# Attention and two routed networks: gates stored beside the rows of x, first keys issued by ACT, last addition on DVE

## The chip, the core and the metric

The kernel runs on one core of a Trainium2 chip. A core has five engines that run side by side and meet only at semaphores: PE (TensorE, matmuls and transposes), DVE (VectorE), ACT (ScalarE), POOL (GpSimd) and SP (SyncE, which here only issues DMAs). Transfers run on 16 DMA engines, whoever issues them; SP and ACT have a hardware queue each, POOL's is filled by software and is the one that can gather and scatter rows by index.

The metric is the time of one execution in device microseconds, as a median over runs. One execution was taken by the hardware profiler, and all rows below are of that one.

## The reference

Three stages, on arrays of 32-bit floats. B, H, S, D = 4, 8, 576, 64; N = B·S = 2304 rows of C = H·D = 512 columns; E = 8 experts with F = 1024 hidden columns.

```
attention, for each b and h:
    local = softmax(causal(q kT / 8)) v
    phi(x) = (x if x > 0 else exp(x) - 1) + 1
    memory = (phi(q) M_prev) / (phi(q) z_prev + 1e-6)
    out = sigmoid(beta_h) * memory + (1 - sigmoid(beta_h)) * local
x = out as rows (b, s) of 512 columns (h, d)

first routed network:
    rows with x . w_skip > 0 only, the others stay as they are
    logits = x w_gate;  e = argmax(logits);  gate = softmax(logits)[e]
    x = x + gate * (relu(x w1[e]) w2[e])

second routed network:
    logits = (x/|x|) . (emb_e/|emb_e|) / tau;  e = argmax;  gate = softmax(logits)[e]
    out = gate * (relu(x w1[e]) w2[e])
```

## The kernel before

**Attention** runs over 16 pairs of heads. PE turns q and k of a pair (L1164), multiplies them into scores (L1183, L1203), turns the probabilities (L1217), multiplies with v (L1244) and with the memory (L1255) and turns the output back (L1265). DVE takes maxima (L910) and scales the parts (L882, L891), ACT exponentiates (L708) and copies (L684). POOL adds the local and the memory part into the tile `x` (`add_pair`, L571); the last of these additions stands between attention and the router. SP issues all loads of heads, one DMA per head and a third for the last 64 rows of both (`load_heads`, L445 and L447); ACT issues the small loads at its start (L660 to L665). `x` stays in SBUF, 20 tiles of 128 rows (4 batches of 5 tiles, the fifth half empty), and SP also stores it to `x_mid` in DRAM (L480).

**The router** (L1299 to L1343) turns x and multiplies it with the router's columns `wr`. **The routing** is done once for each network (the loop over l = 0, 1 in DVE's code, L944 to L1091). DVE finds each row's expert, sums the exponentials (`ss`, L1012), counts rows for each expert (L1017 to L1024) and computes for each row its place: a unit (`in_unit`) and a row in the unit (`row_hot`). Each expert gets whole units of 64 rows in the first network, of 128 in the second. PE then *sorts* by matmuls of one-hot tables: L1361 gives the row numbers (`ids`, L1053 and L1054).

The gate of a row is 1 / (ss + 1e-9) (L1048, L1049), since the largest exponential is 1. It goes through a second sorting: POOL splits it into three bfloat16 parts (`split_gates`, L589 to L595), DVE multiplies the one-hot table with each (L1062), PE sorts them (L1366), and DVE adds the three parts up (L1083 to L1086).

**The units.** POOL gathers a unit's rows from `x_mid` into `xrow` by an indirect DMA (L599), PE turns them (`turn_unit`, L1371), ACT copies them, PE multiplies with w1 (L1424 small, L1400 full), ACT applies relu, PE multiplies with w2 (L1445, L1413), and DVE applies the gate of the unit: `this_gate` is copied out of `gates` (L1107, L1136), the result is written to `yrow`, and POOL scatters it (L604), in the first network back to `x_mid`, in the second to the output. The first network also adds the old row (`xres`) and writes each unit's products for the second router to `lg_mid` (the other use of L604). At the end of the first network SP loads `lg_mid` (L505), and the second routing begins. There are 10 small units and 22 full ones.

**What sets the order.** Every engine runs its own list in the order of the code, with semaphore waits. Weights are loaded by SP into four buffers (L431, L432); the load for expert e+4 is issued when expert e is done, and the eight DMAs for the last of them stand in SP's queue while the second routing runs. The first gather of a network waits for `ids_ready` (L617), the first unit's transposes for it (L1377).

## Time and profile before

| | us |
|---|---|
| median of 3 runs | 767.27 |
| lowest and highest | 765.07, 767.53 |
| the profiled execution | 762.0 |
| its span, from the first to the last recorded work | 760.0 |
| PE busy | 682.1 (90%) |
| DVE busy | 255.3 (34%) |
| ACT busy | 261.9 (34%) |
| POOL busy | 144.3 (19%) |
| mean granted clock of PE | 0.95 of full |

Attention lies at 0 to 246 us, router and first routing at 246 to 289, the small units at 289 to 400, the second routing at 400 to 429 and the full units at 429 to 750. A busy share is a mean over these parts; which engine sets the time in a part is read from the waits there. In the rows, an instruction's line is a line of the kernel before, `out<-in` are its tiles, and the brackets behind an entry give the idle time of its engine before it and what ended it. `issue` means that nothing recorded was waited for. `PEclk` is the granted share of PE's clock: 1.00 is 2.4 GHz and 0.50 is 1.2 GHz.

### The profile page before, as it was taken

Reading aid. Unit: us, or ns where it says so; the run is one execution under the profiler, and the core shown is the slowest. Engines: PE = TensorE matmul, PEld = TensorE weight load, DVE = VectorE, ACT = ScalarE, POOL = GpSimd, SP = SyncE. Lnnn points to the kernel's source line nnn. Section 1 sums busy time; section 2 is a strip of 40 time slices with the busy share of each in tenths; the row PEclk is TensorE's granted clock in tenths of the full one; section 3 lists DMA queues with packets and bytes.
Section 4 is the critical chain, followed back from the end, with each engine's and each line's share of the span. In section 5 each row is a group of like instructions: output and inputs, shape, how many; then the busy total and the mean of one; then the engine's idle time right before and its main releaser. Section 6 shows DMA issues by size and latency. Waiting matters only on the chain.

```text
span 760.0 us, 13858 instructions
## 1 busy us (share of the span) xinstructions
PE 682.1 (90%) x5014; PEld 484.5 (64%) x5015; DVE 255.3 (34%) x730; ACT 261.9 (34%) x713; POOL 144.3 (19%) x149
## 2 busy tenths in 40 slices
PE   4999999999998939977971699999999999999993
PEld 2667666666665626645641666776776776776771
DVE  4566766766765682212225301000000100100100
ACT  3776676666764372222331011111111111111110
POOL 3222222122121011322230111111111111111111
PEclk9999999999999959989995699999999999999998
DMA  6356476466330703899667110100288601011000
GB/s 126 85 161 169 112 207 167 118 194 170 86 95 10 256 1 88 322 375 357 232 232 225 31 36 33 41 28 28 84 316 323 239 28 34 22 41 35 27 28 13
DMA packets 103769, 98.29 MB, mean 129 GB/s; under 512 B 71416, under 2 KB 76552, under 8 KB 103728
## 3 DMA queue, kind: packets, MB, share of 16 engines
q1 hardware_dynamic: 97168, 87.15, 35.7%
q0 software_dynamic: 5152, 10.56, 4.5%
q8 instruction: 25, 0.41, 0.2%
q10 hardware_dynamic: 1408, 0.04, 0.1%
q14 instruction: 16, 0.13, 0.1%
HBM read 89.79 MB, written 12.44 MB: 135 GB/s over the span
## 4 chain that ended last, share of the span: by engine, by line
PE 80%; DMA 7%; DVE 5%; ACT 3%; issue 3%; POOL 0%; SPq 0%; DVEq 0%; POOLq 0%; ACTq 0%
PE out_ps L1413 19%; PE pS L1400 16%; PE out_ps L1244 7%; PE ring L1217 6%; PE pS L1183 6%; PE ring L1400 5%; DMA x_mid<-pT,this_ids 3%; PE out_ps L1445 3%; PE pS L1203 2%; PE ring L1255 2%; PE ring L1371 2%; DMA probs<-x_mid,next_ids 2%; PE ring L1164 1%; PE pS L1424 1%; PE ring L1265 1%
## 5 line engine op out<-in xcount | busy, mean ns | idle before, releaser
L1413 PE MATMUL out_ps<-w,probs 128*128 128x512 f32 x352 | 154.7, 592 | 0.0
L1400 PEld LDWEIGHTS pS<-probs,w 128*128 128x128 f32 x1056 | 122.7, 194 | 11.6 <-issue 10.1
L1400 PE MATMUL pS<-probs,w 128*128 128x128 f32 x1056 | 122.9, 277 | 1.2 <-ACT probs L758 1.2
L1413 PEld LDWEIGHTS out_ps<-w,probs 128*128 128x128 f32 x352 | 65.2, 190 | 73.7 <-issue 73.7
L794 ACT ACTIVATE probs<-pS 128x256 f32<-128x256 f32 x66 | 25.4, 384 | 235.1 <-PE pS L1400 235.1
L684 ACT COPY pT<-ring 128x384 f32<-128x384 f32 (+2 forms) x128 | 58.1, 494 | 71.3 <-PE ring L1217 70.5
L1140 DVE TENSOR_SCALAR pT<-out_ps,this_gate 128x512 f32<-128x512 f32 x22 | 16.5, 751 | 190.4 <-PE out_ps L1413 190.4
L599 POOL DMA_INDIRECT probs<-x_mid,next_ids x34 | 35.6, 1048 | 185.8 <-PE ring L1371 137.6
L708 ACT ACTIVATE probs<-pS,nmax 128x128 f32<-128x128 f32 (+3 forms) x128 | 66.3, 533 | 3.8 <-DVE nmax L910 2.7
L910 DVE TENSOR_REDUCE nmax<-pS 128x2 f32<-128x256 f32 (+1 forms) x64 | 51.3, 822 | 45.1 <-PE pS L1191 35.0
L1244 PE MATMUL out_ps<-pT,w 128*64 128x128 f32 (+3 forms) x896 | 60.6, 271 | 0.8 <-DVE w L901 0.8
L1217 PE MATMUL ring<-ident,probs 128*128 128x128 f32 (+1 forms) x400 | 58.7, 277 | 0.5 <-ACT w L690 0.5
L1244 PEld LDWEIGHTS out_ps<-pT,w 128*64 128x64 f32 (+1 forms) x896 | 43.4, 136 | 12.8 <-issue 5.4
L604 POOL DMA_INDIRECT out_dram<-pT,this_ids x22 | 22.3, 1013 | 148.7 <-issue 121.7
L571 POOL TENSOR_TENSOR x<-t_both 128x640 f32<-128x640 f32 x16 | 30.4, 1899 | 102.4 <-DVE t_both L891 102.4
L1183 PE MATMUL pS<-w 64*128 64x128 f32 (+3 forms) x256 | 49.0, 481 | 0.7 <-DVE w L828 0.7
L1217 PEld LDWEIGHTS ring<-ident,probs 128*128 128x128 f32 (+1 forms) x400 | 42.8, 140 | 8.4 <-ACT probs L708 7.2
L1400 PE MATMUL ring<-probs,w 128*128 128x128 f32 x352 | 42.9, 275 | 0.0
L581 POOL TENSOR_SCALAR rphi<-w 128x576 f32<-128x576 f32 x16 | 26.4, 1648 | 80.8 <-ACT w L690 75.8
L1400 PEld LDWEIGHTS ring<-probs,w 128*128 128x128 f32 x352 | 41.1, 192 | 0.0
L1445 PE MATMUL out_ps<-w,probs 128*64 128x512 f32 x160 | 38.3, 622 | 0.0
L1136 DVE COPY this_gate<-gates 128x1 f32 x22 | 3.4, 154 | 102.7 <-DMA out_dram<-pT,this_ids 102.7
(231 smaller groups left out, 779.0 us busy)
## 6 DMA issues: line engine op xcount, KB each, us to landing
w<-in_moe_w_dram SPq DMA_DIRECT2D x128, 512.0 KB, 7.0
x_mid<-x SPq DMA_DIRECT2D x8, 640.0 KB, 4.3
w<-in_q_dram SPq DMA_DIRECT2D x32, 128.0 KB, 2.5
w<-in_k_dram SPq DMA_DIRECT2D x32, 128.0 KB, 2.5
w<-in_v_dram SPq DMA_DIRECT2D x32, 128.0 KB, 2.5
probs<-x_mid,next_ids POOLq DMA_INDIRECT x34, 3.3
w<-in_q_dram SPq DMA_DIRECT2D x16, 32.0 KB, 2.6
w<-in_k_dram SPq DMA_DIRECT2D x16, 32.0 KB, 2.5
```

Of the source, the lines that this page charges most:

```text
L571: pool.tensor_tensor(x[:, b * NT:(b + 1) * NT, g * 2 * D:(g + 1) * 2 * D].rearrange("p i (h d) -> p i h d", h=2), t_loc, t_mem, ALU.add).t ...
L581: pool.tensor_scalar(rphi[:, :], qT[p % 2], 0.0, None, ALU.max).then_inc(relu_made, 1)
L599: pool.indirect_dma_start(out=xrow[0:UNIT[l], :], out_offset=None, in_=x_mid[:, :], in_offset=bass.IndirectOffsetOnAxis(ap=which, axis=0), ...
L684: nc.scalar.copy(pT[0:r, (p * NS + t) % 2, at:at + width], bank("prob", p, (t, j))[0:r, 0:width]).then_inc(pkept, 1)
L708: nc.scalar.activation(probs[:, at:at + KW[i]], src, ACT.Exp, bias=nmax[:, p % 2, i, h:h + 1], accum_out=den[:, p % 2, i, h:h + 1]).then_i ...
L910: last = nc.vector.tensor_reduce(nmax[:, p % 2, i, :], score_ps[s % 2][:, :, n * P:n * P + KW[i]], X, ALU.max, negate=True)
L1183: nc.tensor.matmul(dst[:, h, n * P:n * P + KW[i]], qT[p % 2][d, i * P:(i + 1) * P], kT[p % 2][d, 0:KW[i]], start=n == 0, stop=False)
L1217: last = nc.tensor.transpose(dst[0:r, n * P:(n + 1) * P], probs[:, at:at + r], ident[:, :])
L1244: last = nc.tensor.matmul(dst, raw[p % 2][2][0:k, kb, d], src[0:k, at:at + n], start=kb == 0, stop=kb == i)
L1400: last = nc.tensor.matmul(h_ps[f // 2][:, f % 2 * U:(f % 2 + 1) * U], w1_sb[n][:, c, f * P:(f + 1) * P], xT[:, c, :], start=c == 0, stop=c ...
L1413: last = nc.tensor.matmul(y_ps[:, :], hT[:, f, :], w2_sb[n][:, f, :], start=f == 0, stop=f == FC - 1)
L1445: last = nc.tensor.matmul(y_ps[a * M:(a + 1) * M, :], hT0[:, f, a * M:(a + 1) * M], w2_sb[n][:, a * (FC // 2) + f, :], start=f == 0, stop= ...
```

## The change

**Gates in the rows.** `x_mid` gets two more columns for each row (RW = 514). Each gate is written there, with a zero beside it, by one DMA of SP for each routing, and every gather brings a row with its gate. The second sorting goes: POOL's split, DVE's three products, PE's twenty matmuls, DVE's three additions. The reciprocal moves ahead of the counting. The first gather of each network now waits for the store of the gates too. In the first network the gate is read out of `xres` directly; in the second it is copied out of `xrow` into `gates1` (two columns, for this unit and the next).

```diff
-    x_mid = nc.dram_tensor("x_mid", (NP2, C), fp32)
+    x_mid = nc.dram_tensor("x_mid", (NP2, RW), fp32)
...
-        xrow = pr[:, 0:C]
-        xT = pr[:, C:C + KC * U].rearrange("p (c n) -> p c n", c=KC)
+        xrow = pr[:, 0:RW]
+        xT = pr[:, RW:RW + KC * U].rearrange("p (c n) -> p c n", c=KC)
...
+            def store_gates(l):
+
+                sp.wait_ge(r_summed[l], 1)
+                sp.dma_start(x_mid.rearrange("(j p) c -> p j c", p=P)[:, :, C:C + 2], gate_pairs[:, :, :]).then_inc(gates_stored, 16)
+
             for l in range(2):
+                if l:
+                    total = sp.value_load(tab[0][0:1, E:E + 1], min_val=E, max_val=MAXUS[0] - 1)
+                    sp.wait_ge(y_stored[0], total * 16)
+                    take_waits(sp)
+                store_gates(l)
                 sp.wait_ge(tab_ready[l], 1)
...
-                split_gates(l)
...
+                pool.wait_ge(gates_stored, 16 * (l + 1))
                 pool.wait_ge(ids_ready[l], 1)
                 gather_rows(l, ids[l][0:UNIT[l], 1:2])
...
                 rlink(nc.vector.tensor_reduce(ss[:, :], le[:, :, :], X, ALU.add))
+                rlink(nc.vector.tensor_scalar(ss[:, :], ss[:, :], 1e-9, None, ALU.add))
+                nc.vector.reciprocal(gate_pairs[:, :, 0], ss[:, :]).then_inc(r_summed[l], 1)
...
-                for k in range(3):
-                    ins = nc.vector.tensor_tensor(gate_hot[l][:, :, k, :], in_unit[l],
-                                                  g_part[:, k, :].unsqueeze(2).to_broadcast([P, J, MAXUS[l]]), ALU.mult)
-                ins.then_inc(gates_hot[l], 1)
...
-                for j in range(J):
-                    last = nc.tensor.matmul(gate_ps[l], row_hot[l][:, j, :], gate_hot[l][:, j, :, :], start=j == 0, stop=j == J - 1)
-                last.then_inc(gates_sorted[l], 1)
...
-                        nc.vector.tensor_copy(this_gate[half, :], gates[0][half, ds(u, 1)])
...
-                        nc.vector.scalar_tensor_tensor(yrow[half, :], y_high, this_gate[half, :], xres[half, :],
+                        nc.vector.scalar_tensor_tensor(yrow[half, :], y_high, xres[half, C:C + 1], xres[half, 0:C],
                                                        ALU.mult, ALU.add).then_inc(y_kept[0], 1)
...
-                        nc.vector.tensor_copy(this_gate[:, :], gates[1][:, ds(u, 1)])
+                        dve.wait_ge(next_set[1], u + 2)
+                        nc.vector.tensor_copy(this_gate[:, :], gates1[:, 0:1]).then_inc(gate_moved, 1)
+                        dve.wait_ge(gate_moved, u + 1)
+                        nc.vector.tensor_copy(gates1[:, 0:1], gates1[:, 1:2])
...
                         dve.wait_ge(xrow_loaded[1], (u + 3) * 16)
+                        nc.vector.tensor_copy(gates1[:, 1:2], xrow[:, C:C + 1])
```

**First keys on ACT.** ACT issues the three loads of the first k, then beta and tau, for which it now waits alone (`beta_loaded`). SP issues the first q and goes on with the next pair; the router's small loads follow load_qk(2), behind a wait for POOL's memset of `wr`. POOL counts `consts_made` up once after the causal masks, and PE starts on that.

```diff
-            load_qk(0)
+            load_heads(0, 0, q_v, qk_loaded[0])
...
             load_qk(2)
+            sp.wait_ge(wr_cleared, 1)
+            sp.dma_start(wr[:, :, 0:E], moe_w_gate.rearrange("(c p) e -> p c e", p=P)).then_inc(small_loads, 16)
+            for c in range(KC):
+                sp.dma_start(wr[:, c, E:E + 1], moe_w_skip[c * P:(c + 1) * P].unsqueeze(1)).then_inc(small_loads, 16)
+            sp.dma_start(emb[:, :], moe2_expert_emb).then_inc(small_loads, 16)
...
+            pool.sem_inc(consts_made, 1)
...
+            load_two_heads(act, 0, 1, k_v, qk_loaded[0])
+            act.dma_start(betab[:, :], beta.partition_broadcast(P)).then_inc(beta_loaded, 16)
+            act.dma_start(taub[:, 0:1], moe2_tau.partition_broadcast(P)).then_inc(beta_loaded, 16)
...
-            act.wait_ge(small_loads, 16 * SMALL)
+            act.wait_ge(beta_loaded, 32)
```

`load_two_heads` is the old `load_heads` with the queue as an argument. **The last addition** goes from POOL to DVE:

```diff
-            add_pair(NP - 1)
+            pool.wait_ge(added, NP)
             pool.memset(ones, 1.0).then_inc(tables_set, 1)
...
+            dve.wait_ge(added, NP - 1)
+            dve.wait_ge(mem_kept, 2 * NP)
+            dve.wait_ge(loc_kept, 2 * NP)
+            nc.vector.tensor_tensor(x[:, (B - 1) * NT:B * NT, C - 2 * D:C].rearrange("p i (h d) -> p i h d", h=2),
+                                    t_loc, t_mem, ALU.add).then_inc(added, 1)
```

The order of the instructions at three places follows. Line numbers of the changed kernel are its own.

POOL at the first routing, before: from the memset of `ones` to the first two gathers.

```order
L585 MEMSET probs 128x128
L592 CAST rphi<-ss 128x20 [waits r_summed0]
L594 TENSOR_TENSOR rphi<-ss,rphi 128x20 [waits pool_chain]
L592 CAST rphi<-rphi 128x20 [waits pool_chain]
L594 TENSOR_TENSOR rphi<-rphi 128x20 [waits pool_chain]
L592 CAST rphi<-rphi 128x20 [waits pool_chain]
L599 DMA probs<-x_mid,ids 64x512 [waits pool_chain,ids_ready0,x_stored]
L623 DMA lg_mid<-lg 128x20x9 [waits r_squared,lg2_made]
L599 DMA probs<-x_mid,next_ids 64x512 [waits x_copied,next_set0,x_turned0]
```

POOL at the first routing, in the changed kernel:

```order
L593 TENSOR_TENSOR x<-t_both 128x5x128 [waits loc_kept,mem_kept] x2
L607 MEMSET probs 128x128 [waits added]
L611 DMA probs<-x_mid,ids 64x514 [waits ids_ready0,gates_stored,x_stored]
L635 DMA lg_mid<-lg 128x20x9 [waits r_squared,lg2_made]
L611 DMA probs<-x_mid,next_ids 64x514 [waits x_copied,next_set0,x_turned0]
```

The five operations of the split are gone, and the first gather waits for `gates_stored` in place of the chain of the split.

SP at its start, before: the loads of the first two pairs.

```order
L445 DMA w<-in_q_dram 128x4x64 x2
L447 DMA w<-in_q_dram 64x2x64
L445 DMA w<-in_k_dram 128x4x64 x2
L447 DMA w<-in_k_dram 64x2x64
L445 DMA w<-in_q_dram 128x4x64 x2
L447 DMA w<-in_q_dram 64x2x64
L445 DMA w<-in_k_dram 128x4x64 x2
L447 DMA w<-in_k_dram 64x2x64
```

ACT and then SP at their start, in the changed kernel:

```order
L442 DMA w<-in_k_dram 128x4x64 x2
L444 DMA w<-in_k_dram 64x2x64
L673 DMA betab<-in_beta_dram 128x8
L674 DMA taub<-in_moe_tau_dram 128x1
L698 ACT_TABLE_LOAD
L698 COPY w<-ring 128x512 [waits turned]
```

```order
L442 DMA w<-in_q_dram 128x4x64 x2
L444 DMA w<-in_q_dram 64x2x64
L442 DMA w<-in_q_dram 128x4x64 x2
L444 DMA w<-in_q_dram 64x2x64
L442 DMA w<-in_k_dram 128x4x64 x2
L444 DMA w<-in_k_dram 64x2x64
```

The first k stands on ACT's queue, and SP's second pair has moved up behind the first q.

SP at the second routing, before: the last weight loads issued in the first network, then the wait for the table.

```order
L431 DMA w<-in_moe_w_dram 128x1024
L432 DMA w<-in_moe_w_dram 128x2x512
L519 TENSOR_LOAD tab [waits tab_ready1]
L519 ISA x2
L431 DMA w<-in_moe_w_dram 128x1024 [waits y_done1]
```

SP there, in the changed kernel:

```order
L432 DMA w<-in_moe_w_dram 128x1024
L433 DMA w<-in_moe_w_dram 128x2x512
L527 TENSOR_LOAD tab
L527 ISA x2
L528 REGISTER_ALU
L523 DMA x_mid<-gate_pairs 128x20x2 [waits y_stored0,r_summed1]
L538 TENSOR_LOAD tab [waits tab_ready1]
L538 ISA x2
```

The second store of the gates stands behind the weight loads of the last buffer and ahead of the wait for the table.

## Rows read from the trace of the kernel before

**Rows 1.** The page, its chain of waits by line, whole span.

```profile
PE out_ps L1413 19%; PE pS L1400 16%; PE out_ps L1244 7%; PE ring L1217 6%; PE pS L1183 6%; PE ring L1400 5%; DMA x_mid<-pT,this_ids 3%; PE out_ps L1445 3%; PE pS L1203 2%; PE ring L1255 2%; PE ring L1371 2%; DMA probs<-x_mid,next_ids 2%; PE ring L1164 1%; PE pS L1424 1%; PE ring L1265 1%
```

**Rows 2.** Chain of waits, start to 16 us: start us, us, what.

```profile
0.82 0.44 SPq L445
...
2.64 0.59 SPq L445
...
3.82 4.51 DMA w<-in_k_dram
...
8.46 1.95 PE ring L1164 x8
```

**Rows 3.** Stretches: length; busy us of PE, PEld, DVE, ACT, POOL; PEclk, DMA share, GB/s.

```profile
3.00:4.00 1.00, 0.00 (x0) 0.00 (x0) 0.00 (x0) 0.00 (x0) 0.79 (x4) 1.00 0.56 113
7.00:8.00 1.00, 0.00 (x0) 0.00 (x0) 0.00 (x0) 0.00 (x0) 0.00 (x0) 1.00 1.34 181
```

**Rows 4.** Timeline, end of attention: start us, us, engine, line, what [idle <-releaser].

```profile
243.98 0.89 DVE L891 TENSOR_TENSOR t_both<-ring,c_loc 128x512 f32<-128x512 f32 x2 [0.75 <-PE ring L1265]
245.01 1.53 POOL L571 TENSOR_TENSOR x<-t_both 128x640 f32<-128x640 f32 x1 [6.95 <-DVE t_both L891]
...
246.60 0.41 PE L1328 MATMUL pS<-ident,emb 8*128 8x8 f32 x4 [2.55 <-POOL x L571]
```

**Rows 5.** Timeline, end of the first routing and its first unit.

```profile
279.19 0.17 DVE L1048 TENSOR_SCALAR ss<-ss 128x20 f32<-128x20 f32 x1
279.39 0.28 DVE L1049 RECIPROCAL ss<-ss 128x20 f32<-128x20 f32 x1
...
279.88 0.19 DVE L1054 TENSOR_TENSOR ids<-probs,pS 64x45 uint32<-64x45 f32 x1
...
282.17 1.22 POOL L599 DMA_INDIRECT probs<-x_mid,ids  x1 [1.09 <-ACT ring L725]
...
283.40 1.39 POOL L623 DMA_DIRECT2D lg_mid<-lg  x1
285.25 0.14 DVE L1076 COPY next_ids<-ids 128x1 uint32<-128x1 uint32 x1
...
287.79 1.02 PE L1371 MATMUL ring<-ident,probs 128*128 128x128 f32 x4
...
289.27 3.67 PE L1424 MATMUL pS<-w,probs 128*64 128x256 f32 x32 [0.46 <-ACT probs L758]
```

**Rows 6.** Stretches with the granted clock, first and second routing.

```profile
270.00:288.00 18.00, 7.13 (x62) 6.34 (x62) 13.02 (x51) 10.98 (x29) 3.66 (x7) 0.50 0.10 6
431.00:432.00 1.00, 1.00 (x7) 1.00 (x6) 0.00 (x0) 0.00 (x0) 0.00 (x0) 0.53 0.45 180
```

**Rows 7.** Chain of waits, the loop of small units.

```profile
307.86 0.09 DVE this_gate L1107
...
328.94 6.28 DMA probs<-x_mid,next_ids
```

**Rows 8.** Timeline, the second routing.

```profile
411.27 0.31 DVE L1012 TENSOR_REDUCE ss<-rphi 128x20 f32<-128x160 f32 x1
...
420.58 0.18 DVE L1054 TENSOR_TENSOR ids<-gates,pS 128x27 uint32<-128x27 f32 x1
...
422.98 1.24 POOL L599 DMA_INDIRECT probs<-x_mid,ids  x1 [1.14 <-issue]
...
429.00 7.00 PE L1400 MATMUL pS<-probs,w 128*128 128x128 f32 x48 [1.17 <-ACT probs L758]
```

**Rows 9.** Stretches, the DMA share behind the weights and under the 36-byte store.

```profile
418.00:419.00 1.00, 1.00 (x8) 0.65 (x7) 1.00 (x8) 0.00 (x0) 0.00 (x0) 0.50 0.10 37
285.25:287.50 2.25, 2.11 (x19) 2.12 (x20) 0.47 (x3) 0.00 (x0) 0.00 (x0) 0.50 0.71 41
```

**Rows 10.** DMA issues: what, queue, count, KB each, us to landing.

```profile
lg_mid<-lg POOLq DMA_DIRECT2D x1, 90.0 KB, 7.9
lg<-lg_mid SPq DMA_DIRECT2D x1, 90.0 KB, 3.4
```

96 lines of the change are left out of this document (39 added, 57 removed).

## The prediction

> **What bounds the kernel now.** I read the page first. The largest pieces of its chain of waits are PE's matmuls of the second feed-forward network (L1413 and L1400) and of attention (L1244, L1217, L1183) [rows 1]. The change touches none of them, so it can only act where the chain leaves PE. I then read the chain in order of time for such places, and the timeline around each. There are five.
>
> (a) The start. The chain goes through SP's issues of the first q and k and through the last k load, which is issued at 3.82 us and takes 4.51, to 8.33; PE's first transposes start at 8.46 [rows 2].
> (b) The end of attention. DVE scales the last values, POOL adds 128x640 in 1.53 us, and only then, at 246.60, PE starts the router [rows 4].
> (c) The first routing. The ids are written at 279.88 + 0.19 = 280.07. POOL splits the gates meanwhile and gathers the first rows at 282.17, 1.09 us after its last operation of the split (281.08). They have landed when DVE copies at 285.25, but PE is still behind the gate sorting L1366, until its transposes of these rows at 287.79 [rows 5].
> (d) The loop of ten small units. Scatters stand on the chain with 3% of the span and gathers with 2% [rows 1]; in order of time these are four scatters and three gathers, the longest gather 6.28 us. Behind each scatter DVE starts with the copy of the gate, L1107 [rows 7].
> (e) The second routing. Ids at 420.58 + 0.18 = 420.76, POOL's gather at 422.98, PE's first unit at 429.00 [rows 8].
>
> **The start.** ACT now issues the three loads of the first k while SP issues q. SP's q pieces begin at 0.82 and its k pieces at 2.64 [rows 2]; if k begins with q, k's last issue moves from 3.82 to about 3.82 - 1.82 = 2.0. Could the transfers eat that? The DMA share is 0.56 at 3 to 4 us and 1.34 at 7 to 8 [rows 3]: early on the engines starve for issues, later they are full. Filling three such half-empty microseconds saves about 1.5 us even if the bytes set the end, and the small loads of the router leave this stretch. The bounds are 0 (the next pair's q is now issued beside k) and 2.2; I take **-1.7**. Beta and tau stay on ACT behind k, and ACT waits for those two alone. The router's small loads go to SP behind load_qk(2) and a wait for POOL's memset of wr; their first reader is the router, 230 us later, and SP's next heads are a pair (14 us) ahead of PE, which hides some 3 us of issues. POOL's constants for PE are announced earlier, so they do not take k's place. From here the chain is PE's, and the pair loop starts sooner by the whole amount.
>
> **The last addition.** DVE adds 128x640. The nearest row is L891: 640 elements, in two instructions, 0.89 us [rows 4]; one instruction I put at 0.8, against POOL's 1.53. Bounds 0 (DVE no faster over two operands of SBUF) and -0.9; I take **-0.75**. DVE is idle there, and what is queued behind the add are the router's copies, which need it anyway. POOL's memset of `ones` follows the add and is needed only after all of PE's transposes.
>
> **The first routing.** Added on the chain: the addition of 1e-9 and the reciprocal move ahead of tmpj and the counts. They start at 279.19 and 279.39, the second takes 0.28 [rows 5]: +0.45 with the hand-over. In their old place they were hidden behind PE's sorting, so nothing comes back for them. Removed: POOL's five small operations. The gather now starts 1.09 after the last of them (281.08 to 282.17); if it starts about as long after the ids, 280.07 + 0.45 + 1.05 = 281.55, 0.6 earlier. The stored gates are no obstacle here: SP issues them at about 271 into an empty queue, and the nearest store, 2560 pieces of 36 bytes, landed 7.9 us after its issue [rows 10], which gives 279. The rows land 3.1 us after the gather starts (285.25 - 282.17), at 284.6, and PE no longer has L1366 in front: its transposes start 3.2 us sooner than 287.79. DVE's L1062, which waited for ACT's squares, goes as well; it stood beside the gather.
>
> The granted clock takes part of it back. It was 0.50, the lower level, from 270 to 288 [rows 6], and then L1424 ran its 32 matmuls in 3.67 us [rows 5] at the full level; L1366 and the transposes had kept PE busy just before. In the second routing PE starts L1400 at 429.00 [rows 8] at the lower level, and the clock is at 0.53 as late as 431 to 432 [rows 6]: 2.9 us, of which half, 1.45, is lost. I charge this to L1424: -3.2 + 1.45 = **-1.75**. Bounds: -3.2 if the clock is back in time, and +0.45 if all of L1424 runs at half its rate (3.67 more).
>
> **The loop of small units.** L1107 goes, 0.09 us on the chain [rows 7], four times: -0.4. The rows grow from 2048 to 2056 bytes and no longer start at multiples of 2048. 0.4% more bytes are nothing; for the starts I put +0.2 over the seven transfers. DVE copies 514 elements for 512. Together **-0.2**; bounds -0.4 and what the slow rival gives. In the large units the gate comes out of the gathered row by up to three copies of one column each, on a DVE that waits most of a unit for PE: nothing, 22 times.
>
> **The second routing.** Again +0.45 on DVE, and the split goes: a gather at 420.76 + 0.45 + 1.05 = 422.25, 0.7 before 422.98. The gate sorting was hidden behind the gather here and brings no more. But the gather now waits for a second gate store, too. SP issues it after the reciprocal, about 0.9 behind L1012's 411.27, at 412.2 [rows 8], behind eight weight loads in its own queue, and these fill the engines until 418.2 (the share is 0.10 in 418 to 419) [rows 9]. Then come 2560 pieces of 8 bytes. The 36-byte store moved its data from 285.25 to 287.5 [rows 9], issued at 283.4, and landed at 291.3, 3.8 us after the data. That gives 418.2 + 2.2 + 3.8 = 424.2 and a gather about 1 us behind: +2.2. The load of the same table by SP took 3.4 us [rows 10], 3.0 without the issue: 421.2, just in time: -0.7. The one row is nearest by direction, the other by queue, so I take the middle, **+0.7**, and keep both ends.
>
> A rule of the Trainium skill bears on this: "DMA: Bandwidth & Descriptors", section "Queues, rings and completion order", says that on each DMA engine the pieces of one issuer are taken in ring order. By that rule the gate store cannot pass the weights; without it the store would land long before the ids, the term would be -0.7 and the sum -5.1. No row here shows a small store behind large loads.
>
> **The sum.** -1.7 - 0.75 - 1.75 - 0.2 + 0.7 = -3.7 us. The profiled execution took 762.0 us (span 760.0), so 758.3. The median of the runs shown is 767.27, 5.3 above it; the sum is carried over: 767.3 - 3.7 = **763.6 us**.
>
> **Rivals.**
> *The first units start cold.* All of L1424 at half rate, +0.45 in place of -1.75: sum -1.5, 765.8, no change that can be measured. For it: PE has no work between its sorting and the transposes to lift the clock. Against it: L1400 was back after 2.9 us.
> *The second gate store is late.* +2.2 in place of +0.7: sum -2.2, 765.1. Against it: SP's load of the table.
> *The start is bound by bytes.* 0 in place of -1.7: sum -2.0, 765.3. For it: the share of 1.34. Against it: the 0.56 before.
> *Rows at odd addresses, the slow side.* x_mid is written and read in rows of a 2056-byte pitch. A gather beside the weights takes 6.28 us [rows 7]; in a quiet stretch it was there 3.1 us after its start (first routing). The 3.2 us between are turns lost to the weights. If odd rows need 40% more turns, each of the seven transfers on the chain costs 1.3 more: +9.1, together +5.4, 772.7. It decides from (3.7 + 2.3) / 7 = 0.9 us per transfer. Against it: each row stays one contiguous piece on both sides.
> The Trainium skill speaks for this side ("DMA: Bandwidth & Descriptors", "How a descriptor splits into AXI transactions"): a piece that does not start at a multiple of 256 bytes needs extra transactions. As an estimate from that page, 2056 bytes make 9 or 10 where 2048 made 8; an eighth to a quarter of 6 us, seven times, is +5 to +10, and the time would be 769 to 774. No row of x_mid has such a start before the change.
>
> **Chances.** The forecast 0.60 (own range 760 to 765); cold units, a late store or no gain at the start 0.28; odd rows 0.12. About 0.3% of this kernel, 2.3 us, can be told from no change: faster is below 765.0. Nearly all of the forecast and a few hundredths of the next case lie there: faster 0.60, same 0.27, slower 0.13. A range of 760.0 to 769.0 leaves out 2 in 10, mostly on the slow side.
>
> **What would show it.** Right: PE's first transposes near 6.8; the router 2.4 us before 246.60; the first gather near 279 and its transposes 3.1 us behind; the first 32 matmuls of L1424 in about 5.1 us; the second routing's gather within 4.5 us of the ids, released by the gate store. Wrong: q and k still landing at 8; gathers of the loop above 7 us; L1424's first pass in 7; a last addition on DVE above 1.2.

## The result and the profile after

The changed kernel takes 757.32 us (median of 16 runs, 754.88 to 762.22), beside 764.89 us for the kernel before (16 runs, 760.63 to 769.55). The ratio is 0.991, with a 95% interval of 0.9886 to 0.9934. That is 6.9 us by the ratio and 7.6 by the medians, some twice the 3.7 that were forecast, and the time lies below the forecast range of 760 to 769. The sign was right and the size was not. About 2.4 us of the miss in the absolute time is the level: the three runs that the forecast started from had a median of 767.27, the larger sample has 764.89.

The profiled execution of the changed kernel is its slowest, 762.22 us with a span of 760.5; that of before, 762.0, was on its fast side. Set side by side these two show no gain at all. Only stages can be compared, and only with an eye on how far a stage varies by itself. The page's chain by line answers to [rows 1]:

```profile
PE 81%; DMA 9%; DVE 4%; issue 2%; ACT 2%; POOLq 0%; DVEq 0%; ACTq 0%; POOL 0%
PE out_ps L1414 19%; PE pS L1401 16%; PE out_ps L1249 7%; PE ring L1222 6%; PE pS L1188 6%; PE ring L1401 5%; PE out_ps L1445 4%; DMA probs<-x_mid,next_ids 4%; PE pS L1208 2%; PE ring L1260 2%; PE ring L1372 2%; DMA x_mid<-pT,this_ids 2%; PE pS L1425 2%; PE ring L1169 1%; DMA x_mid<-gate_pairs 1%
```

The gathers have gone from 2% to 4%, the scatters from 3% to 2%, and the store of the gates is new, with 1%. Now the five places of the forecast. The start, in the chain of waits (start, us, what), beside [rows 2]:

```profile
0.81 0.52 ACTq L442
...
1.94 3.88 DMA w<-in_k_dram
5.82 0.14 issue
5.95 1.95 PE ring L1169 x8
```

The last k load is issued at 1.94 for 3.82, lands in 3.88 for 4.51, and TensorE starts at 5.95 for 8.46: 2.5 us gained, where 1.7 were forecast. The end of attention, in the timeline, beside [rows 4]:

```profile
242.50 0.82 DVE L943 TENSOR_TENSOR x<-t_both 128x640 f32<-128x640 f32 x1
243.38 0.59 PE L1334 MATMUL pS<-ident,emb 8*128 8x8 f32 x4 [1.83 <-DVE x L943]
```

The addition takes VectorE 0.82 us for POOL's 1.53, and the router starts at 243.38 instead of 246.60. Less the start's 2.5 that leaves 0.7 for the addition, as forecast. Then the first routing, in the timeline, beside [rows 5]:

```profile
268.79 0.37 SPq L523 DMA_DIRECT2D x_mid<-gate_pairs  x1
...
278.08 0.19 DVE L1067 TENSOR_TENSOR ids<-probs,pS 64x45 uint32<-64x45 f32 x1
...
279.30 1.22 POOL L611 DMA_INDIRECT probs<-x_mid,ids  x1 [35.70 <-issue]
282.13 1.08 PE L1372 MATMUL ring<-ident,probs 128*128 128x128 f32 x4 [4.32 <-DMA probs<-x_mid,ids]
283.25 0.38 ACT L766 COPY probs<-ring 128x256 f32<-128x256 f32 x1 [2.95 <-PE ring L1372]
285.05 6.17 PE L1425 MATMUL pS<-w,probs 128*64 128x256 f32 x32 [1.83 <-issue]
```

The gather starts 1.0 us behind the ids, and the transposes of the rows 2.8 us behind it; in before they came 5.6 us behind it. But ACT's copy ends at 283.63 and the w1 matmuls start at 285.05, 1.4 us of "issue" that before did not have, and the 32 of them take 6.17 us for 3.67. The stretches show why the second of these is so (length; busy of PE, PEld, DVE, ACT, POOL; granted clock, DMA share, GB/s):

```profile
282.00:290.00 8.00, 6.04 (x28) 3.60 (x30) 1.20 (x5) 0.76 (x2) 1.29 (x2) 0.50 0.25 17
290.00:292.50 2.50, 2.50 (x23) 1.75 (x20) 0.00 (x0) 0.82 (x3) 0.00 (x0) 0.97 0.00 0
```

The clock stays at the lower level, 1.2 GHz, until about 290. In before it was back sooner, and the same 32 matmuls ran at the full level from 289.27 [rows 5]. Last the second routing, in the chain of waits, beside [rows 8]:

```profile
412.09 0.29 DVE gate_pairs L1028
412.38 0.02 issue
412.40 9.56 DMA x_mid<-gate_pairs
...
422.02 0.73 issue
422.75 3.42 DMA probs<-x_mid,ids
```

The gates' store is on the chain here and lands at 421.96, 0.6 us behind the second ids (421.20 + 0.18); the gather starts 0.8 behind it, at 422.75.

This table is made from the starts of the same instructions in five profiles (the last two kernels come below). The columns add up to the span.

| stage, us | before | changed | changed, 2nd profile | cut_before | cut_after |
|---|---|---|---|---|---|
| to the router | 246.6 | 243.4 | 243.3 | 246.7 | 243.4 |
| router to the first w2 matmul | 47.7 | 49.2 | 48.0 | 49.2 | 49.0 |
| to the first scatter | 6.9 | 6.9 | 6.9 | 6.9 | 6.9 |
| first scatter to the last lg_mid scatter | 100.8 | 102.8 | 98.0 | 86.1 | 86.6 |
| to the second routing's gather | 21.0 | 20.5 | 20.3 | 20.9 | 20.9 |
| to the first full w2 matmul | 15.1 | 15.8 | 14.8 | 15.9 | 15.2 |
| to the end | 321.9 | 322.0 | 321.9 | 321.9 | 321.9 |

The last row is the same to 0.1 us: the copies of the gate in the large units are free, as forecast. The fourth differs by nearly 5 us between two executions of one kernel, whose spans differ by 7.3. That is the largest part of the difference.

### The profile page after: what moved, and what is told of

The parts are those of the page before. It is cut to its first block, busy times and chain, and to the rows that moved or that the text cites. A ratio compares the mean times of both kernels' runs of the same rounds, so it can differ in the third digit from the quotient of the medians.

```text
span 760.5 us, 13800 instructions
## 1 busy us (share of the span) xinstructions
PE 684.1 (90%) x4974; PEld 484.4 (64%) x4975; DVE 253.4 (33%) x755; ACT 261.9 (34%) x713; POOL 139.8 (18%) x139
## 4 chain that ended last, share of the span: by engine, by line
PE 81%; DMA 9%; DVE 4%; issue 2%; ACT 2%; POOLq 0%; DVEq 0%; ACTq 0%; POOL 0%
PE out_ps L1414 19%; PE pS L1401 16%; PE out_ps L1249 7%; PE ring L1222 6%; PE pS L1188 6%; PE ring L1401 5%; PE out_ps L1445 4%; DMA probs<-x_mid,next_ids 4%; PE pS L1208 2%; PE ring L1260 2%; PE ring L1372 2%; DMA x_mid<-pT,this_ids 2%; PE pS L1425 2%; PE ring L1169 1%; DMA x_mid<-gate_pairs 1%
## 5 line engine op out<-in xcount | busy, mean ns | idle before, releaser
L593 POOL TENSOR_TENSOR x<-t_both 128x640 f32<-128x640 f32 x15 | 28.8, 1917 | 95.1 <-DVE t_both L899 95.1
L1425 PE MATMUL pS<-w,probs 128*64 128x256 f32 x320 | 39.9, 400 | 1.8 <-issue 1.8
L1372 PE MATMUL ring<-ident,probs 128*128 128x128 f32 x136 | 22.4, 290 | 20.5 <-DMA probs<-x_mid,next_ids 10.8
```

The source lines that it names most:

```text
L1372: last = nc.tensor.transpose(xt_ps[:, c * U:(c + 1) * U], xrow[:, c * P:(c + 1) * P], ident[0:U, 0:U])
L1425: last = nc.tensor.matmul(h0_ps[g][a * M:(a + 1) * M, :], xT[:, c, 0:M], w1_sb[n][:, c, a * HF + g * HQ:a * HF + (g + 1) * HQ], start=c == ...
```

## The experiments

Each kernel ran in five rounds beside the kernel before on the same chip; the medians of before on the four chips lie between 763.7 and 764.7 us. Ratios are to before, with 95% intervals.

**The parts by themselves.** `start_only` is before with ACT's loads of the first keys and the small loads moved, `add_only` with the last addition on VectorE, `gates_only` with the gates in the rows; `after_again` is the changed kernel once more.

```diff
 start_only:  +load_two_heads(act, 0, 1, k_v, qk_loaded[0])     (ACT)
 add_only:    +nc.vector.tensor_tensor(x[...], t_loc, t_mem, ALU.add)   -add_pair(NP - 1)
 gates_only:  +sp.dma_start(x_mid[... C:C + 2], gate_pairs)     -gate_hot, -gates_sorted
```

> Only the start is changed: ACT issues the first k, SP issues the router's small loads later. Theory A (the start is worth its whole shift): PE's first transposes move from 8.46 us to about 5.95, and the median falls by 2.5 us; the attention loop passes the shift on unchanged. Theory B (the shift is lost further down, in the loop of small units or in a lower granted clock): first transposes at 5.95 as well, but the median falls by under 1 us.

Measured: 762.07, 0.9977 (0.996 to 0.9994): -1.8 us, between the two theories, and the interval (-0.5 to -3.1) leaves out neither. In its profile the first transposes start at 6.29 and the router 2.2 us sooner than in before.

> Only the last addition is moved from POOL to DVE. Theory A (the addition alone): the router's first matmul starts 0.7 us sooner, 245.9 in place of 246.6, and the median falls by 0.7. Theory B (the clock decides): with the shorter idle stretch of PE the granted clock falls at another moment of the router; the router's transposes take up to 1.5 us less or 1.5 us more, and the median moves by anything from -2.2 to +0.8.

Measured: 763.32, 0.9987 (0.9969 to 1.0006): -1.0 us, not told from nothing by the time alone. The addition takes 0.82 us in its profile, and the router starts 0.4 us sooner than in before, at 246.16; the rows of the changed kernel above have 0.7.

> Only the gates in the rows: no second sorting, one store of the gates for each routing. If the three parts add up to the measured -7 us of the whole, this part is worth about -3.8 (the start -2.5, the addition -0.7). Theory A (my forecast's mechanism, first routing -1.75, loop -0.2, second routing +0.7): -1.2. Theory B (the profiled execution of the changed kernel is typical: transposes of the first unit 3.5 us sooner, but 1.4 us of PE's sequencer and 2.5 us of the lower clock in L1425 eat it): 0 to +0.5. Theory C (other executions keep the clock better than the profiled one, and the loop of small units gains by its copies and its waits): -3.5 to -4.

Measured: 760.17, 0.9939 (0.9916 to 0.9963): -4.7 us, beyond all three theories by the middle value, with C's -3.5 to -4 inside the interval and A and B outside. The mis-sized part is this one.

> The changed kernel once more, for a second profiled execution on the same chip as its parts. The profiled one took 762.2 us, the slowest of its 16 runs, whose median is 757.3. If the slowness was in the granted clock, this one shows the router's transposes (L1304) or the first units (L1425, L1401) sooner at the full level: together 3 to 5 us less between 243 and 440 us. If it was in the loop of small units, the stretch from the first scatter to the load of lg_mid is some 100 us in place of 104.8. Median expected 757 to 758.

Measured: 757.45, 0.9915 (0.9886 to 0.9945). The parts add up: 1.8 + 1.0 + 4.7 = 7.5 against 6.5 here and 6.9 by the first ratio, so beside the other two the gates are worth about 4.

**The rows' width.** `wide_rows` is before with rows of 514 words.

```diff
-x_mid = nc.dram_tensor("x_mid", (NP2, C), fp32)
+x_mid = nc.dram_tensor("x_mid", (NP2, C + 2), fp32)
```

> The kernel before with one thing changed: a row of x_mid is 514 words instead of 512, so that the unit gathers and scatters move 2056 bytes per row as in the changed kernel; the second sorting stays, and the two extra words hold zeros that nobody reads. It asks whether the width or the spacing of the rows is what made the gates part worth 4.7 us. Theory W (rows 2056 bytes apart make the 34 gathers and 10 scatters land sooner than rows 2048 bytes apart): about 760, ratio about 0.995, with the stretch from the first scatter to the last lg_mid scatter near 98 us instead of 100.8 to 103.7. Theory G (the gain comes from taking the second sorting and the copy of the gate off the engines): the time of before, 764 +- 1, ratio 1.000 +- 0.0015. My own recorded bounds for the two extra words were 0 to a few us of loss in all.

Measured: 764.24, 0.9998 (0.9983 to 1.0013). Rows 2056 bytes apart cost nothing and bring nothing. That settles the rival of the odd rows, and with it the estimate of +5 to +10 us that the forecast drew from the Trainium skill ("DMA: Bandwidth & Descriptors", "How a descriptor splits into AXI transactions"): for whole rows of 2056 bytes the runs don't show the extra transactions in the time. The estimate was also too wide. Rows that start at multiples of 8 bytes touch 9 blocks of 256 bytes each, never 10, where aligned rows of 2048 bytes touch 8; counted by that section this is an eighth of 6 us, seven times, as an estimate +5 us, and the interval of the measured ratio leaves that out too.

**The give-back of the first unit.** `early_ranges` puts TensorE's register loads of the first unit range ahead of its wait for the gather. `kept_busy` and `busy_more` fill its waits with transposes that nobody reads, and `all_three` joins both with the second gate store on ACT's queue.

```diff
+first, end = unit_range(0, 0)        # early_ranges, busy_more, all_three
 pe.wait_ge(xrow_loaded[l], 16)
...
+for i in range(count):               # kept_busy, busy_more, all_three
+    nc.tensor.transpose(xt_ps[:, 0:P], ident[:, :], ident[:, :])
...
-store_gates(l)                       # all_three: SP, behind the weights
+store_gates(act, 1)                  # behind the exponentials
```

> The changed kernel, with TensorE's waits for the weights and its two register loads of the first unit range put ahead of its wait for the first gather (the loop over the two halves of the experts is written out for that). In the profile of the changed kernel 1.41 us of 'issue' stand between the end of ACT's copy of the turned rows (283.64) and the first small w1 matmul (285.05); in before 0.04 us stood there, since the sequencer had run ahead while the 20 matmuls of the second sorting were still in TensorE's queue. Theory S (these register loads are what the sequencer does in the 1.41 us): that issue falls to under 0.2 us, the first w1 matmul starts 1.4 us sooner behind the gather, the second routing gains 0 to 0.7, and the time is 755.3 to 756.2 against 757.4 for the changed kernel. Rival C (the first unit is limited by the lowered clock only, or the stretch is given back in the loop): the first w1 matmul may start sooner, but the time stays at 757.4 +- 0.8. Rival L (twice as much code in TensorE's stream costs more in the loop than it saves): above 758.5.

Measured: 758.71, 0.9929 (0.9903 to 0.9954). That is where rival L put it, but the intervals don't tell it from the changed kernel, and the two kernels below that have the same longer code (busy_more, all_three) are not slow. The chain of waits of its first unit:

```profile
281.19 1.10 PE ring L1372 x4
282.30 0.02 issue
282.32 0.38 ACT probs L766
282.70 0.04 issue
282.75 1.54 PE pS L1433 x5
```

The 1.4 us of issue are gone, so they were the register loads. In before TensorE's sequencer had done them while its 20 matmuls of the second sorting were still running: a wait at an engine's head exposes what used to be done ahead. sort_back, below, shows that cover directly. The time did not fall with the 1.4 us. Why is open; the intervals are wider than the effect.

> The changed kernel, with transposes of the identity into an unused bank put where TensorE waits in both routings: 12 and 24 ahead of the rank matmuls, 20 and 20 ahead of the sorting, 16 and 20 ahead of the wait for the first gather. Nothing reads them. In the changed kernel the granted clock is 0.50 from about 267 to 290, and the 32 small w1 matmuls of the first unit take 6.17 us against 3.6 for those of later units; the 48 of the first full unit take 8.03. Theory C (what the shorter wait of the first routing gained was given back because TensorE was still at the lower level): the fillers keep the granted clock at or near 1.00, the first unit's 32 take about 3.6 to 4, the first sorting's 20 matmuls about half of 2.96, and the stretch from the first maxima of the router to the first w2 matmul falls from 27.2 by about 4 us; with the second routing the time is 750 to 753. Rival N (the fillers run at the lower level themselves and raise nothing): the time stays at 757.4 or is up to 2 us above it, because the fillers end late and hold the sorting up.

Measured: 755.83, 0.9888 (0.9869 to 0.9908), about 1.5 us below the changed kernel, where 4 to 7 were expected. Its fillers ended before the rows landed, and the clock was at 0.52 again from 282 to 286. So they did not cover the wait for the gather.

> The changed kernel with the unit ranges loaded early and more fillers for TensorE (16 and 36 ahead of the rank matmuls, 36 and 36 ahead of the sorting, 30 and 36 ahead of the first gather's landing). In kept_busy the granted clock fell to 0.52 from 282 to 286 and the 32 small w1 matmuls of the first unit still took some 6 us; TensorE had been idle from 280.3. Theory C: with the wait for the gather filled up, the clock stays at 1.00 through the first unit, which then reaches its w2 matmuls about 4 us behind its turn instead of 10.5 in the changed kernel, and the same at the second routing: 752 to 754. Rival N: the loop absorbs what the first unit gains and only the second routing's part is seen: 755 to 756.

Measured: 756.59, 0.9897 (0.9876 to 0.9919). Its timeline:

```profile
282.39 0.60 PE L1377 MATMUL ring<-ident,probs 128*128 128x128 f32 x4
283.46 3.67 PE L1439 MATMUL pS<-w,probs 128*64 128x256 f32 x32 [0.46 <-ACT probs L766]
288.81 0.66 PE L1377 MATMUL ring<-ident,probs 128*128 128x128 f32 x4 [1.68 <-DMA probs<-x_mid,next_ids]
```

and its stretch with the clock:

```profile
282.40:290.30 7.90, 5.76 (x52) 3.89 (x50) 0.72 (x3) 1.72 (x6) 0.98 (x1) 1.00 0.18 11
```

The clock is at its higher level throughout and the 32 matmuls take 3.67 us again, so the 6.17 were the clock. What is late next is the second gather: TensorE waits 1.68 us for it. Where 752 to 754 (theory C) was expected, the time is near rival N's 755 to 756: the 1.1 us by which its first w2 matmul comes sooner than in the second profile of the changed kernel can't be told in the time.

> The changed kernel with the early unit ranges of early_ranges, the fillers of kept_busy, and the second store of the gates issued from ACT's queue, right behind the exponentials, instead of SP's, where it stood behind the weight loads' issues (issued at 412.40, landed at 421.96, on the chain of waits). If theories S and C both hold and the store of the gates holds up the second gather by 0 to 0.8 us: 748 to 751.5. If only S holds: 755. If the parts hold nothing: 757.4. The store's own theory: issued at about 410.1 it lands by 419.7, ahead of the ids at 421.2, and the second gather starts with the ids; rival: its landing time is a matter of the 512 KB weight loads ahead of it in the same 16 engines, and it lands no sooner than 421.

Measured: 756.2, 0.9894 (0.9869 to 0.9919), where 748 to 751.5 was expected if all parts held. The chain of its second routing:

```profile
407.04 9.51 DMA x_mid<-gate_pairs
...
417.34 3.38 DMA probs<-x_mid,ids
```

For the store the rival held. From ACT's queue, with no weights ahead of it, it takes 9.51 us, as it took 9.56 from SP's, so its place in SP's queue is not what holds it. Its many small pieces are not it either: in the first routing of the changed kernel, with the DMA engines empty, the same store landed 4.3 us after its issue:

```profile
x_mid<-gate_pairs SPq DMA_DIRECT2D x1, 20.0 KB, 4.3
```

What holds it are the weights in the same DMA engines. The traffic of all_three from 413 to 414 us, by queue (packets, MB, share of the 16 engines; q10 is ACT's, q1 is SP's):

```profile
q10 hardware_dynamic: 1834, 0.01, 105.0%
q1 hardware_dynamic: 24, 0.03, 9.3%
```

Up to 413 us only 626 of the 2576 packets of the store had moved, beside 0.33 to 0.43 MB of weights in each us. The other 1950 moved between 413 and 415, when all but 0.03 MB of the weights had gone, and the store landed at 416.55. The Trainium skill ("DMA: Bandwidth & Descriptors", "Queues, rings and completion order") has a rule for the end of a transfer: the increment that tells of it lands only behind every earlier write of that DMA engine, across its queues. The trace agrees with it but does not test it, since most of the store's own packets were late. The ring order of one issuer, which the forecast had cited, can't hold a store on a queue that has no weights.

**Where the gates' 4 us are.** `sort_back` is the changed kernel with the second sorting put back in the first routing, `copy_back` with one VectorE copy put back at the head of a pass of the loop, `pause` with POOL busy ahead of the first gather.

```diff
 sort_back:  +gate_hot[...] = in_unit * g_part;  +20 matmuls into gate_ps
 copy_back:  +nc.vector.tensor_copy(this_gate[half, :], blocks[0][half, ds(u, 1)])
 pause:      +for _ in range(9): link(pool.tensor_tensor(pause, pause, pause, ALU.add))
```

> The changed kernel with the second sorting put back in the first routing, and there alone: POOL splits the gates into three parts, VectorE multiplies them into the one-hot table, TensorE runs its 20 matmuls of 128x135, VectorE adds the sorted gates up. Its result is used by nobody; the gates still come with the rows. It asks where the 3.9 us (757.4 against 761.3 of before less the start and the addition) of the gates part lie. Theory F (in the first routing, as I recorded it with 1.75 to 3.2): the first unit's turn starts about 5.6 us behind the first gather instead of 2.8, and the time is 759.5 to 761. Theory E (elsewhere: in the loop and the second routing): the first w2 matmul starts at the same time behind the router as in the changed kernel, since before's first unit takes 3.7 us for its 32 w1 matmuls and this one's 6.2, and the time is 757.4 +- 0.8.

Measured: 760.9, 0.9961 (0.9942 to 0.998): 3.5 us slower than the changed kernel, give or take 2.7 by the two intervals; theory F by the time. But by its profile theory E: its first w2 matmul stands at 291.48, and at 291.34 in the second profile of the changed kernel. The chains of waits of the two show what cancels. In sort_back, with the 20 matmuls in front, the transposes start at 284.96, and then

```profile
286.38 0.04 issue
286.42 3.67 PE pS L1458 x32
```

while in the second profile of the changed kernel they start at 280.90, and then

```profile
282.41 1.38 issue
283.79 6.16 PE pS L1425 x32
```

The transposes start 4.1 us later, and 3.8 of it come back: 1.3 us of register loads, which lie under the matmuls again, and 2.5 us of clock.

> The changed kernel with one small VectorE copy put back at the head of each pass of the first expert loop, where before copied the unit's gate (0.09 us each, 0.13 with what lies behind it; 10 passes). Its result is not used. In before this copy stood between the landing of a scatter and the copy of the next rows, which releases the next gather. Theory L (the loop passes on what the chain gains, and more, since a sooner gather meets fewer weight loads): the time rises by 1 to 3 us, to 758.4 to 760.4, and the stretch from the first scatter to the last lg_mid scatter by as much. Rival N (the loop is paced by the weight loads): within 0.6 us of 757.4.

Measured: 757.65, 0.9909 (0.989 to 0.9928). The copy in the loop costs nothing.

> The changed kernel with POOL kept busy for about 3 us (a memset and nine additions of 128x96) between the first ids and the issue of the first gather. It asks how much of a delay ahead of the first unit reaches the end. Theory R (rigid: everything behind is a chain): 760.4, +3. Theory G (given back: the loop is held by the weight loads, which do not wait for the first gather until they free a buffer, and a later start meets the same end): 757.4 to 758.9, the loop shorter by 1.5 to 3 us in its stretch from first scatter to last lg_mid scatter.

Measured: 762.75, 0.9976 (0.9956 to 0.9996). The pause came out at 4.0 us (the gather starts at 282.39), the first w2 matmul is 3.5 us later than in the second profile of the changed kernel, and the time 5.3 us longer by the medians and 4.7 by the ratios, with an interval of about 2.7 to either side. The loop took 98.1 us in its profile, 98.0 in that second profile, and gave nothing back: theory R.

So the second sorting costs 3.5 us although the stage it stands in does not grow. In sort_back's profile the loop took 101.6 us, for 98.0, and the second routing up to its first w2 matmul 37.1, for 35.1, though neither was edited. TensorE's waits for gathers between the first and the last scatter (us in total, times, longest) are, in before,

```profile
PE ring L1371 <- DMA probs<-x_mid,next_ids: 10.6, 3, 4.5
```

in sort_back

```profile
PE ring L1405 <- DMA probs<-x_mid,next_ids: 11.3, 3, 4.6
```

and in the second profile of the changed kernel

```profile
PE ring L1372 <- DMA probs<-x_mid,next_ids: 8.9, 6, 2.4
```

The same ten units wait 8.9 to 11.3 us in the three, in a few long waits or in more short ones. One of the long ones in before, in the timeline (the wait stands in brackets):

```profile
335.26 1.11 PE L1371 MATMUL ring<-ident,probs 128*128 128x128 f32 x4 [4.51 <-DMA probs<-x_mid,next_ids]
```

and the stretches around it (columns as above):

```profile
328.00:332.00 4.00, 2.75 (x26) 1.62 (x22) 1.92 (x6) 0.77 (x2) 2.45 (x3) 1.00 1.04 398
332.00:336.00 4.00, 0.73 (x4) 0.74 (x5) 0.15 (x1) 0.00 (x0) 0.71 (x1) 0.62 1.00 374
336.00:340.00 4.00, 4.00 (x16) 2.36 (x16) 0.70 (x3) 1.89 (x6) 0.97 (x1) 0.53 0.92 326
```

TensorE is idle for 4.51 us, the granted clock falls to 0.62 and 0.53, and the transposes take 1.11 us for 0.66. In gates_only the same unit, in the timeline, waits less:

```profile
334.66 0.66 PE L1357 MATMUL ring<-ident,probs 128*128 128x128 f32 x4 [2.86 <-DMA probs<-x_mid,next_ids]
```

and this is the stretch of its w2 matmuls:

```profile
336.00:340.00 4.00, 4.00 (x27) 1.59 (x26) 0.56 (x2) 1.53 (x6) 0.90 (x1) 1.00 1.05 395
```

The clock stays at 1.00 there; it falls once in that loop, to 0.65 at 356 to 360 us, around a wait of 2.3. The Trainium skill ("TensorE: Matmul & The Clock Gate", "HAM oscillation — how this bites in real kernels") tells of such a loop: TensorE idles in a wait for a DMA of each round and starts the next one at the lower clock. The unit at 335 us of before agrees with it, but in this loop it is not so in every round. Over the fourteen profiles with the loop as it was, the stage falls in two groups. Eight have a longest wait of 3.6 to 4.7 us and a mean clock of 0.92 to 0.94, and take 100.4 to 103.7 us; six have a longest wait of 2.4 to 3.2 and a clock of 0.95 or 0.96, and take 97.8 to 99.8. Ahead of the stage's last 10 us the clock falls once in each of the six, and twice or more in each of the eight.

**Taking the waits away.** A gather is issued when VectorE has copied the previous rows (xnext), and that copy stood behind the wait for a scatter's landing. The `cut_` kernels move it ahead of that wait.

```diff
+dve.wait_ge(x_shifted, 1)
+nc.vector.tensor_copy(xnext[half, :], xrow[half, :]).then_inc(x_copied, 1)
 with dve.Fori(0, total) as u:
...
-    dve.wait_ge(x_shifted, u + 1)
-    dve.wait_ge(xrow_loaded[0], (u + 2) * 16)
-    nc.vector.tensor_copy(xnext[half, :], xrow[half, :]).then_inc(x_copied, 1)
     dve.wait_ge(y_done[0], u + 1)
...
+    dve.wait_ge(x_shifted, u + 2)
+    nc.vector.tensor_copy(xnext[half, :], xrow[half, :]).then_inc(x_copied, 1)
     dve.wait_ge(y_stored[0], (u + 1) * 16)
```

> The changed kernel with one VectorE copy moved: the copy of the next unit's rows (xnext, which releases the next gather) stands ahead of the wait for the landing of this unit's scatter, at the end of a pass, instead of behind it, at the head of the next pass. In the chains of the first expert loop a gather is issued some 7.6 to 7.9 us after the previous scatter, of which 5.3 to 6.9 are that scatter's landing; TensorE waits for the rows 10 to 17 us in all over ten passes, and where one wait is over 4 us its granted clock is lowered behind it. Theory K (drops of the clock in the loop, which follow long waits for gathers, make the spread of some 7 us between executions of one kernel and part of the difference between kernels): the waits and with them the drops vanish, the stretch from the first scatter to the last lg_mid scatter falls from 98 to 103.7 us to 85 to 93, the time to 744 to 752, and the executions lie within 3 us of each other. Rival W (the loop is paced by 32 weight loads of 512 KB, which would then be late themselves): stretch 96 or more, time 755 to 757, the wait in front of the w1 matmuls instead of the turns.

Measured: 745.04 (743.54 to 746.77), 0.9754 (0.9729 to 0.978): 12.4 us below the changed kernel, and the executions lie within 3.2 us of each other: theory K. In its profile TensorE's waits for gathers in the loop are

```profile
PE ring L1373 <- DMA probs<-x_mid,next_ids: 0.2, 1, 0.2
```

and its loop, up to the last unit, is

```profile
299.30:376.00 76.70, 76.40 (x575) 50.50 (x573) 21.54 (x73) 27.26 (x79) 25.59 (x27) 1.00 0.96 353
```

PE is busy in 76.40 of 76.70 us at a clock of 1.00, and the weights still come in time, with the DMA engines 0.96 busy.

> The kernel before, with the same copy moved in the same way. Theory K says that with the waits of the loop gone the two kernels differ only by what stands in front of and behind the loop in their profiles: about 1.8 for the start, 0.7 to 1 for the addition, 0 to 0.5 for the first routing (the shorter routing is given back by the first unit at the lower clock) and 0.5 to 1 for the second, 3 to 4.5 us in all instead of 6.6 to 7.4. Rival F (the first routing's gain of 3.9 us is real by itself, hidden from the profiles by chance): cut_after is 6.5 to 7.5 us below cut_before, as with the loop untouched.

Measured: 750.11, 0.9827 (0.9802 to 0.9851), 5.1 us above cut_after. That lies between theory K's 3 to 4.5 and rival F's 6.5 to 7.5. The whole change brings 6.9 to 7.6 us with the loop's waits and 5.1 without them, so by this pair 1.8 to 2.5 us of it went through the loop.

> sort_back (the second sorting kept in the first routing beside the gates in the rows) with the same copy moved. Without the move it was 3.5 us slower than the changed kernel, though the first w2 matmul of its profile stood at the same 291.5 (291.3 there). Theory K (what the second sorting costs is its effect on how the waits of the loop fall, two drops of the clock in place of one): cut_sort within 0.8 us of cut_after. Rival F (the sorting costs 3.5 us by itself): cut_sort 3 to 4 us above cut_after.

Measured: 745.6, 0.9769 (0.9743 to 0.9795), 0.6 us above cut_after by the medians, whose executions span 744.3 to 746.63 and 743.54 to 746.77, where sort_back was 3.5 us above the changed kernel. Theory K: the larger part of those 3.5 us, by the medians some 3, exists only while the loop has its waits. The 0.6 is not told from nothing; the executions of the two, on the same chip, overlap almost wholly, which 3.5 us would not allow.

> busy_more (the changed kernel with early unit ranges and fillers in both routings) with the same copy moved. In its profile it gained 1.1 us up to the first w2 matmul and 2.2 in the second routing against the changed kernel, of which 0.9 was seen in the time. If the loop no longer takes it back: 2.5 to 3.5 us below cut_after, which would be the fastest of these kernels. If the loop is held by the weight loads, which start from the first unit's end: 1.5 to 2.5 below.

Measured: 743.97, 0.9731 (0.9702 to 0.9761). It is the fastest median, but its gain of 1.1 us on cut_after is less than both expected ranges (1.5 to 3.5) and not told from nothing. Its six executions spread over 5.6 us (740.76 to 746.4), more than in the other three; the cause is open. So cut_after, one copy moved, is the version to take: 19 us below before, 12 below the changed kernel.

## Why the forecast missed

**The start.** Forecast -1.7. By the time -1.8, by the profiles -2.2 to -2.5. The mechanism was right: k's last issue was put at 2.0 and came at 1.94. The landing was put at the recorded 4.51 us and took 3.88, and the bytes did not set the end.

**The last addition.** Forecast -0.75, with 0.8 us for the addition. It took 0.82, and the traces have -0.4 to -0.7; right within what can be told.

**The first routing.** Forecast -1.75, from 3.2 us gained ahead of the first unit and 1.45 given back by the clock. Ahead of the unit it was right: the gather starts 1.0 behind the ids and the transposes 2.8 behind the gather (5.6 before). The give-back was wrong in two terms. The clock took 2.5 (6.17 for 3.67), between the 1.45 and the 3.67 of the recorded rival of the cold first units; I had read the recovery from L1400 of the second routing, which came sooner. And the 1.4 us of register loads I did not see at all, because in before they lay under the matmuls that the change removes: where I had asked what is late next, I asked it of data and not of the sequencer. With both, the stage gains nothing in the profiles, and 0.6 us, not told from nothing, by cut_sort against cut_after. This miss went the other way from the next one and hid a part of it.

**The loop.** Forecast -0.2, the step that failed. I priced the ten units by what is removed on the chain, the copy L1107, and that copy is worth nothing (copy_back). What is worth 2 to 3 us is the second sorting, through the way in which the units' waits for gathers fall behind it: sort_back's 3.5 less cut_sort's 0.6, or 1.8 to 2.5 by cut_before and cut_after. I had rows of it in front of me, the copy L1107 behind a scatter and the gather of 6.28 us behind both in [rows 7], and took them as costs one by one. They were the beat of the loop: scatter lands, VectorE copies, gather goes, TensorE waits.

**The second routing.** Forecast +0.7 between +2.2 and -0.7. The store was on the chain, as said. Over the kernels with this store it landed 9.4 to 10.8 us behind its issue, 0.4 to 1.8 behind the ids that let the gather go, where the middle of the forecast had about 1.5. The gather started 13.6 to 15.0 us behind the router's first maxima, 14.1 in the mean, for 14.3 in before: -0.2 in place of +0.7. From the first maxima to the first w2 matmul the profiles of cut_before and cut_after differ by 1.4 us, but those of before and add_only, which are the same there, by 1.5 (29.4 and 30.9). By the times, 5.1 less 1.8, 1.0 and 0.6, some 1.7 us are left for this stage. The term was too high by one to two us, and its sign is not certain.

**The sum** by measured terms: 1.8 to 2.5, 0.4 to 1.0, 0 to 0.6, 2 to 3 in the loop and 0.2 to 1.7, together 4.4 to 8.8, beside 6.9 to 7.6 measured. The rivals: the cold first unit was real in its place; the late store was real but small, nearer to the early end than to the late one; the start bound by bytes was not there, and wide rows cost nothing.

**Open.** Why the second sorting makes long waits more likely in the loop was not shown. One profile of a kernel shows one execution. Before, add_only, wide_rows, sort_back, copy_back, early_ranges, all_three and the first profile of the changed kernel had a wait of 3.6 us or more; start_only, gates_only, after_again, kept_busy, busy_more and pause had not. So the pattern follows no single edit, and one kernel has both. What is shown is that with the waits gone the 3.5 us shrink to 0.6.

## What to carry to other kernels

Where executions of a kernel differ by more than the effect in question, find the stage that varies and the wait in it first: taking it away was worth more here (12 to 14 us) than all edits around it. When an instruction is removed, ask also what its engine's sequencer did under its cover. A filler that keeps TensorE's clock up can save its 2.5 us in the unit behind it and still show little in the time: in busy_more the next gather was late, and with the loop's waits gone (cut_busy) it was 1.1 us, not told from nothing.

## What was not expected of the hardware

Inside a busy loop the granted clock fell around every wait of 3.6 to 4.7 us that the profiles show (the lowest stretch of 4 us of each has 0.50 to 0.75), around some shorter ones (2.0 in after_again, 2.8 in early_ranges), and not around others (3.15 in pause). Of the long waits some had the next transposes at half rate at once (1.11 us for 0.66), some only later matmuls. The loop of one program took 98.0 us in one execution and 102.8 in another. A store of 20 KB issued while 4 MB of weights were under way took 9.4 to 10.8 us, from either of two queues, and 4.3 to 5.3 with the engines empty.
